# Routed experts with x and h turned by DMA bands and VectorE in place of TensorE transposes, and dense steps taken in pairs

### What is the reference?

```python
# attention, linear: q, k, v are (8, 8, 576, 64)
kv = np.einsum('bhsd,bhse->bhde', k, v)
out = np.einsum('bhsd,bhde->bhse', q, kv)
x = out / sqrt(mean(out * out, -1) + 1e-6) * g_norm      # then (4608, 512)
# dense layer, F1 = 2048
h = x @ w_in
x = (np.maximum(h, 0.0) + alpha * np.minimum(h, 0.0)) @ w_out
# routed experts: E = 8, F2 = 1024, one expert for each row
logits = x @ w_gate
e_idx = np.argmax(logits, axis=1)
gate_w = softmax(logits)[np.arange(N), e_idx]
eom = 1.0 / (1.0 + np.exp(-(x @ w_output_gate)))
for e in range(E):
    mask = e_idx == e
    h = np.maximum(x[mask] @ w1[e], 0.0)
    out[mask] = gate_w[mask, None] * eom[mask, e, None] * (h @ w2[e])
```

### What does the change do?

The dense loop does `hidden(f)`, `hidden(f + 1)`, then `output(f - 2)`, `output(f - 1)`; gT has three buffers instead of two and g32 one instead of two.

On TensorE `h_transpose` and `x_units` are gone, and unit v makes h of unit v + 2 and then y of unit v:

```diff
+                for f in range(0, FC, 2):
                     hidden(t, b, f)
+                    hidden(t, b, f + 1)
                     side(f)
                     if f:
+                        output(t, f - 2)
+                    side(f + 1)
+                    if f:
                         output(t, f - 1)
+                output(t, FC - 2)
                 output(t, FC - 1)
...
-            def h_transpose(u, half):
-                pe.wait_ge(uh_set, 2 * u + half + 3)
-                pe.wait_ge(ut_lo, 2 * u + half + 1)
-                for cc in range(4):
-                    mm = pe.transpose(psO[:, cc * P:(cc + 1) * P], h_sb[:, half, cc * P:(cc + 1) * P], ident[:, :])
-                mm.then_inc(ut_mm, 1)
...
-            def unit(u, r, n, ahead=True):
-                h_transpose(u, 0)
-                h_unit(u, 1)
-                if ahead:
-                    x_units(u + 1, 1 - r, n + r)
-                y_unit(u, 0)
-                h_transpose(u, 1)
-                if ahead:
-                    h_unit(u + 1, 0)
-                y_unit(u, 1)
+                mm.then_inc(uy_mm, 1)
+            def unit(v, r, w=0):
+                h_unit(v + 2, r, 0, v + 1)
+                h_unit(v + 2, r, 1, v + 1)
+                y_unit(v, 0)
+                y_unit(v, 1)
```

The start of the experts on TensorE; after the table is read, the loop runs unit(v) from v = 2 on, and the last two y stand behind it:

```diff
             t = TILES - 1
-            h_unit(0, 0)
+            h_unit(0, 0, 0, -1)
...
                                       ident[:, :])
                 mm.then_inc(y_tr, 1)
-            h_transpose(0, 0)
+            h_unit(1, 1, 0, 0)
...
-            h_unit(0, 1)
-            x_units(1, 1, 0)
-            y_unit(0, 0)
-            h_transpose(0, 1)
+            h_unit(1, 1, 1, 0)
             ranks(t)
...
-            h_unit(1, 0)
-            y_unit(0, 1)
-            unit(1, 1, 0)
-            h_transpose(2, 0)
-            h_unit(2, 1)
-            x_units(3, 1, 1)
-            y_unit(2, 0)
-            h_transpose(2, 1)
+            unit(0, 0)
+            h_unit(3, 1, 0, 2)
             pe.wait_ge(tcol_set, 1)
             for n in range(FIELDS):
                 mm = pe.matmul(psY[0:1, n * COLS:(n + 1) * COLS], tcol[:, n:n + 1], ident[:, 0:COLS],
                                start=True, stop=True)
             mm.then_inc(tab_mm, 1)
-            h_unit(3, 0)
-            y_unit(2, 1)
+            h_unit(3, 1, 1, 2)
+            y_unit(1, 0)
+            y_unit(1, 1)
             pe.wait_ge(tab_set, 1)
-            unit(3, 1, 1)
-            units = pe.value_load(tab[0:1, COUNT, 0:1], min_val=1, max_val=UNITS)
-            over_units(pe, units, unit)
+            done = pe.value_load(tab[0:1, COUNT, 0:1], min_val=N // P - 2, max_val=UNITS - 2)
+            over_units(pe, done, unit)
+            for last in (done, done + 1):
+                y_unit(last, 0)
+                y_unit(last, 1)
```

On GpSimd each tile's rows of y are scattered whole into `sorted_x`, in the order of the experts, with their scale and number in `sorted_m`; the lists and the gathers are gone. ScalarE writes y_sb and h_sb with their columns in bands of 32, so that a row read back by quadrants of partitions can be turned in blocks of 32x32:

```diff
+    rows = nc.dram_tensor("rows", (N, DM), F32).ap()
+    sorted_x = nc.dram_tensor("sorted_x", (SLOTS, DM), F32).ap()
+    sorted_m = nc.dram_tensor("sorted_m", (SLOTS, 2), F32).ap()
+    hs = nc.dram_tensor("hs", (4 * P, F2), F32).ap()
...
+            def fetch_y_again(t):
+                sp.wait_ge(lg_mm, TG * (t + 1))
+                sp.dma_start(y_sb, rows[TILE * t:TILE * (t + 1), :].rearrange("(m p) n -> p m n", p=P)
+                             ).then_inc(y_again, 16)
...
+            def sort_rows(t):
                 pool.wait_ge(slot_set, t + 1)
+                if t < TILES - 1:
+                    pool.wait_ge(y_again, 16 * t + 16)
+                else:
+                    pool.wait_ge(y_set, 3 * t + 6)
+                    pool.wait_ge(x_in[0], 64 * 2)
+                    pool.wait_ge(x_in[1], 64 * 2)
                 pool.sem_inc(pool_passed, 1)
                 for m in range(TG):
-                    pool.indirect_dma_start(lists, bass.IndirectOffsetOnAxis(ap=slot[:, m:m + 1], axis=0),
-                                            meta[:, m, 1:2].bitcast(I32), None).then_inc(listed[m], 16)
+                    pool.indirect_dma_start(sorted_x, bass.IndirectOffsetOnAxis(ap=slot[:, m:m + 1], axis=0),
+                                            y_sb[:, m, :], None).then_inc(x_sorted, 16)
+                pool.wait_ge(meta_set, 2 * t + 2)
+                pool.sem_inc(pool_passed, 1)
                 for m in range(TG):
-                    pool.wait_ge(listed[m], 16 * t + 16)
-                    pool.sem_inc(pool_passed, 1)
-            for t in range(TILES - 1):
...
+                nc.scalar.activation(in_bands(y_sb[:, m, :], CH), psAcc[m][:, :].rearrange("p (c r i) -> p c r i", c=CH, r=4),
+                                     ACT.Copy).then_inc(y_set, 1)
...
+                act.wait_ge(uh_mm, 2 * u + half + 1)
+                if not (isinstance(u, int) and u == 0):
+                    act.wait_ge(h_saved, 16 * u)
+                nc.scalar.activation(in_bands(h_sb, FE)[:, 4 * half:4 * half + 4, :, :],
+                                     psH[half][:, :].rearrange("p (c r i) -> p c r i", c=4, r=4), ACT.Relu
+                                     ).then_inc(uh_set, 1)
```

SyncE's queue loads x, saves h (four slots in DRAM) and fetches it back, in this fixed order:

```diff
+            def load_x(u, r, past):
+                if not (isinstance(past, int) and past < 1):
+                    sp.wait_ge(ux_turned, past)
+                at = offset(u)
+                for quad in range(4):
+                    sp.dma_start(xq[32 * quad:32 * quad + 32, r, :, :],
+                                 sorted_x[bass.ds(at, P), P * quad:P * quad + P].rearrange("(a j) n -> j a n", j=32)
+                                 ).then_inc(x_in[r], 16)
+            def load_meta(u):
+                if not (isinstance(u, int) and u == 0):
+                    sp.wait_ge(scattered, 16 * u)
+                sp.dma_start(umeta[:, :], sorted_m[bass.ds(offset(u), P), :]).then_inc(meta_in, 16)
+            def store_h(u, slot4, past):
+                sp.wait_ge(uh_set, 2 * u + 2)
+                if not (isinstance(u, int) and u < EARLY):
+                    sp.wait_ge(h_back, 64 * past)
+                sp.dma_start(hs[P * slot4:P * slot4 + P, :], h_sb).then_inc(h_saved, 16)
+            def fetch_h(u, slot4):
+                sp.wait_ge(h_saved, 16 * u + 16)
+                if not (isinstance(u, int) and u == 0):
+                    sp.wait_ge(uh_turned, 2 * u)
+                for quad in range(4):
+                    sp.dma_start(hq[32 * quad:32 * quad + 32, :, :],
+                                 hs[P * slot4:P * slot4 + P, 2 * P * quad:2 * P * quad + 2 * P].rearrange(
+                                     "(a j) n -> j a n", j=32)).then_inc(h_back, 16)
             def early_expert(which):
                 return sp.value_load(early[0:1, which:which + 1], min_val=0, max_val=E - 1)
             over_tiles(sp, tile)
             sp.wait_ge(early_set, 4)
-            for n in range(4):
-                load_piece(early_expert(STAR), ORDER[n], n, n)
-            for m in range(TG):
...
-            load_ids(0, 0)
-            load_ids(1, 1)
+            load_expert(early_expert(STAR), 0, 0)
+            sp.wait_ge(x_sorted, 16 * TG * (TILES - 1))
+            sp.wait_ge(m_sorted, 16 * TG * (TILES - 1))
+            load_x(0, 0, -1)
+            load_x(1, 1, 0)
+            load_meta(0)
             load_expert(early_expert(STAR), 1, 4)
-            store_y(TILES - 1)
-            def next_ids(u, r, n):
-                sp.wait_ge(gathered[r], 16 * n + 16)
-                load_ids(u + 2, r)
-            next_ids(0, 0, 0)
-            next_ids(1, 1, 0)
+            load_x(2, 0, 1)
+            load_x(3, 1, 2)
+            store_h(0, 0, -1)
+            sp.wait_ge(lg_mm, TG * TILES)
+            fetch_h(0, 0)
             load_expert(early_expert(SECOND), 0, 8)
-            store_meta(TILES - 1)
+            store_h(1, 1, 0)
+            fetch_h(1, 1)
+            store_h(2, 2, 1)
+            fetch_h(2, 2)
+            sp.wait_ge(x_sorted, 16 * TG * TILES)
+            sp.wait_ge(m_sorted, 16 * TG * TILES)
             sp.wait_ge(tab_set, 1)
-            for m in range(TG):
-                sp.wait_ge(listed[m], 16 * TILES)
-            next_ids(2, 0, 1)
+            load_x(4, 0, 3)
             load_expert(early_expert(SECOND), 1, 12)
-            next_ids(3, 1, 1)
+            load_meta(1)
+            store_h(3, 3, 2)
+            fetch_h(3, 3)
+            load_x(5, 1, 4)
             load_expert(early_expert(THIRD), 0, 16)
-            units = sp.value_load(tab[0:1, COUNT, 0:1], min_val=1, max_val=UNITS)
-            def unit(u, r, n, ahead=True):
-                if ahead:
-                    next_ids(u, r, n)
+            done = sp.value_load(tab[0:1, COUNT, 0:1], min_val=N // P - 2, max_val=UNITS - 2)
+            def unit(v, r, w=0):
+                load_x(v + 4, r, v + 3)
+                load_meta(v)
+                store_h(v + 2, r, v + 1)
+                fetch_h(v + 2, r)
+                u = v + 2
```

(175 more changed lines are left out.)

377 lines of the change are left out of this document (137 added, 240 removed).

### What did one profiled run look like?

How to read it: one execution, slowest core, us unless ns; L and a number is a source line. 1 busy time by engine, 2 the same in 40 slices (tenths; PEclk the granted TensorE clock), 3 DMA queues, 4 the chain that set the end, 5 groups by cost and what they waited for, 6 DMA issues and landing times.

```text
span 1439.3 us, 29283 instructions
## 1 busy us (share of the span) xinstructions
PE 1409.2 (98%) x9239; PEld 1210.8 (84%) x9240; DVE 764.1 (53%) x1876; ACT 490.5 (34%) x1032; POOL 127.1 (9%) x143
## 2 busy tenths in 40 slices
PE   7899999999999999999999999999999999999997
PEld 6788888888888888888888898878888888888885
DVE  4587666666666676666676756652141134344411
ACT  3432333323333323332323222442252244354422
POOL 2000000000000000000000000211111111111111
PEclk9999999999999999999999999999999999999999
DMA  7444242313332213233211113432141124344411
GB/s 218 126 96 100 78 100 79 74 38 99 79 98 80 67 46 100 79 93 85 67 45 45 46 44 70 160 116 84 44 153 47 44 89 155 97 155 157 159 43 33
DMA packets 172329, 129.08 MB, mean 90 GB/s; under 512 B 95099, under 2 KB 135691, under 8 KB 172237
## 3 DMA queue, kind: packets, MB, share of 16 engines
q1 hardware_dynamic: 163676, 105.43, 26.5%
q0 software_dynamic: 7872, 21.09, 4.6%
q10 hardware_dynamic: 688, 1.33, 0.2%
HBM read 100.59 MB, written 28.51 MB: 90 GB/s over the span
## 4 chain that ended last, share of the span: by engine, by line
PE 89%; DMA 3%; DVE 2%; SPq 2%; ACT 2%; issue 1%; POOL 0%; POOLq 0%; ACTq 0%; DVEq 0%
PE psAcc L1493 26%; PE psH L1481 25%; PE psAcc L1618 15%; PE psH L1597 15%; PE psOY L1607 2%; PE psOY L1427 1%; PE psQ L1578 1%; DMA AR<-rows,uid 1%; PE psOY L1389 1%; DMA lists<-meta,slot 1%; SPq L385 1%; SPq L430 1%; PE psOY L1448 1%; DVE W L1085 1%; DMA uid<-lists 1%
## 5 line engine op out<-in xcount | busy, mean ns | idle before, releaser
L1481 PE MATMUL psH<-XG,W 128*128 128x384 f32 x2304 | 434.4, 337 | 4.1 <-DVE W L1087 2.1
L1493 PE MATMUL psAcc<-W,XG 128*128 128x512 f32 x1728 | 436.3, 398 | 0.0
L1481 PEld LDWEIGHTS psH<-XG,W 128*128 128x128 f32 x2304 | 408.9, 188 | 21.2 <-issue 4.7
L1493 PEld LDWEIGHTS psAcc<-W,XG 128*128 128x128 f32 x1728 | 316.5, 188 | 70.2 <-issue 6.9
L784 ACT ACTIVATE XG<-AR 128x128 fp32r<-128x128 f32 (+1 forms) x384 | 132.1, 365 | 531.7 <-DVE AR L1117 529.4
L1597 PE MATMUL psH<-W,XG 128*128 (+1 forms) x996 | 250.4, 400 | 0.1
L1618 PE MATMUL psAcc<-W,XG 128*128 (+1 forms) x984 | 243.5, 396 | 0.0
L1114 DVE TENSOR_SCALAR AR<-psH,acol 128x384 f32<-128x384 f32 x192 | 118.5, 617 | 215.9 <-PE psH L1481 215.4
L1618 PEld LDWEIGHTS psAcc<-W,XG 128*128 128x128 f32 x984 | 182.7, 189 | 37.6 <-issue 0.4
L1597 PEld LDWEIGHTS psH<-W,XG 128*128 128x128 f32 x996 | 180.8, 188 | 37.2 <-DVE W L1095 0.4
L1293 DVE TENSOR_TENSOR XG<-psOY,XG 128x512 fp32r<-128x512 f32 x82 | 56.6, 690 | 218.5 <-ACT XG L842 218.5
(11 more groups left out here) (205 smaller groups left out, 752.3 us busy)
## 6 DMA issues: line engine op xcount, KB each, us to landing
AR<-in_moe_w_dram SPq DMA_DIRECT2D x68, 512.0 KB, 4.6
AR<-in_k_dram SPq DMA_DIRECT2D x16, 576.0 KB, 4.3
rows<-AR SPq DMA_DIRECT2D x36, 256.0 KB, 2.1
AR<-rows SPq DMA_DIRECT2D x132, 64.0 KB, 2.0
AR<-in_v_dram SPq DMA_DIRECT2D x14, 576.0 KB, 5.6
xr<-AR SPq DMA_DIRECT2D x30, 256.0 KB, 4.9
AR<-xr SPq DMA_DIRECT2D x120, 64.0 KB, 2.0
AR<-in_q_dram SPq DMA_DIRECT2D x112, 48.0 KB, 2.2
```

Source lines behind the costliest of these rows:

```text
L1481: mm = pe.matmul(psH[f % 2][:, 0:TILE], w_in_v[:, wp, cc, f * P:(f + 1) * P], xT[:, b, xp, cc, :], start=(cc == 0 and (wp, xp) == PARTS[0] ...
L1493: mm = pe.matmul(psAcc[m][:, :], gT[:, f % 2, gp, m * P:(m + 1) * P], w_out_v[:, wp, f, :], start=(f == 0 and (gp, wp) == PARTS[0]), stop= ...
```

### How long did it take before?

| what | value |
|---|---|
| median of 3 runs | 1445.21 us (1440.66 to 1447.09) |
| the profiled execution, its own time | 1441.11 us |
| its span in the profile | 1439.3 us |
| TensorE matmuls, busy | 1409.2 us (98%) |
| VectorE busy | 764.1 us (53%) |
| ScalarE busy | 490.5 us (34%) |
| GpSimd busy | 127.1 us (9%) |
| VectorE busy, 1060 to 1200 us | 38.84 of 140 us |
| ScalarE busy, 1060 to 1200 us | 51.17 of 140 us |
| dense `hidden` matmuls, 128x384 | 2304, 434.4 us |
| dense `output` matmuls, 128x512 | 1728, 436.3 us |
| TensorE transposes of h, by line, 1060 to 1400 us | 220, 32.9 us |
| TensorE transposes of x, by line, 1060 to 1400 us | 112, 16.7 us |
| scatters of y (one a unit) | 41 |
| VectorE transpose of 128x512 in the dense tiles | 0.70 us |
| VectorE subtraction for a low part of 128x512 | 0.69 us |
| VectorE subtraction for a low part of expert weights, one of four a half | 1.22 us |

### Faster or slower?

Slower: a run takes 2.4% more time than it did.

The change makes the kernel slower: 1479.4 us (median of 4 runs, 1478.1 to 1481.0) against 1444.1 us before; the ratio is 1.0243, with a 95% interval of 1.0223 to 1.0262. The profiled execution took 1479.95 us, its span is 1478.1 us.

What follows compares the result with a forecast made beforehand. TensorE was taken to set the pace in the routed experts. From 1445 us, 54 came off for transposes and 10 + 2 + 2 were added for experts' start, first tile and end: 1405 us, 8 times in 10 between 1388 and 1428.

Steps and rivals of the forecast that it cites:

- The three transposes, 1.3 us a unit, leave the path: Routed experts: two transposes of h and one of x leave TensorE, 1.3 us a unit, 54 us for 41 units.
- h is made two units ahead, some 16 us against a few microseconds for each transfer, so no stall in the steady part: Routed experts: h, stored and fetched again, is ready some 16 us before use, so transfers cause no steady stall.
- VectorE has 5 to 6 us of work in a unit, 5 us more with a split: Routed experts: VectorE works 5 to 6 us in an 11 us unit, about 5 us more where weights are split.
- Pairs of dense steps bring almost nothing: Dense tiles: hidden and output already follow without a gap, 2.08 us after 2.08 us, so pairing gains almost nothing.
- The first tile may lose 2 us: First dense tile: a pair wants its second weight group earlier, which may cost 2 us.
- 10 us are taken back where the experts start: Start of the experts: unit 4 waits for scattered rows, table and load, with fewer finished h; some 10 us lost.
- The other side: Routed experts: fixed order of ScalarE, VectorE and queue adds 2 us a unit, 82 us lost, about 1475 us; slower 0.06.
- the 14 us that the forecast adds for the first tile, the start and the end: Added losses: 2 us first tile, 10 us experts' start, 2 us end, where h has one buffer and two output products follow.

### Why was the prediction wrong?

The change was predicted to take 1405 us (1388 to 1428), 39 us less than before, and it took 1479.4 us, 35 us more. The main cause is a loop through SyncE's queue. Each unit's load of scales, 1 KB, was issued behind loads of expert weights that wait for the split of earlier weights; ScalarE can't evacuate y without the scales, and splits the next weights after that. With the scales' load moved to GpSimd's queue, and nothing else, the kernel took 1452.3 us, 27 us less (29 us by the ratios to the kernel before, 1.0243 and 1.0044).

- "The three transposes, 1.3 us a unit, leave the path": right. With h fetched one pass later, most units without a split came 10.87 us apart, against 12.34 us before, and in the change itself 11.1 to 11.5 us.
- "h is made two units ahead, some 16 us against a few microseconds for each transfer, so no stall in the steady part": this step failed. It added up the lengths of transfers and of engine work, and did not follow the order in which one queue issues them. Here a wait for the split of a piece of weights held back the loads of x and of the scales behind it. (By TensorE's order h is even made four blocks of 5.4 us, 22 us, ahead of its use; it did not help.) In the change the units in which weights are split came 15.8 us and more apart, 16.2 us in the loop that was followed. Two such units and the one behind them make a group of three. Six of these groups took 41.9 to 44.7 us each where 33 had been expected, 259.9 us together in place of 198; this is 62 of the 74 us between forecast and measurement.
- The landing of h was waited for in line on the same queue, as a second and smaller chain. With the store of h put on ScalarE's queue besides, the kernel took 1434.4 us, a ratio of 0.9963 to before; that is 12 us less by the ratios. These two moves turn 2.4% slower into 0.4% faster with the same matmuls, splits and bytes.
- "VectorE has 5 to 6 us of work in a unit, 5 us more with a split": the first is too high. Three turns of 0.70 us and three low parts of 0.69 us are 4.2 us, by the prediction's own figures and by the trace of the change. The second is right (four low parts of weights at 1.22 us). VectorE was busy for 93.16 of the 200 us from 1200 to 1400, and did not set the pace by its own work.
- "Pairs of dense steps bring almost nothing": right. With the steps single again the kernel took 1482.9 us against 1479.4 us, and the intervals overlap.
- "The first tile may lose 2 us": the dense part ended 6.5 us later than before, in one profile each, and all of it was lost in the first 100 us. The wait that was named, for the low parts of dense weights, grew from 2.1 to 11.1 us there (5.0 us with single steps). But neither single steps nor the table's padding issued later brought the end of the dense part forward clearly, so what causes the delay stays open.
- "10 us are taken back where the experts start": too low. From the first expert matmul to the fourth evacuation of y it took 79.3 us against 62.2 before, 17 us more. The first two intervals between outputs of units were 20.3 and 15.8 us; the first group of weight splits falls there, in the same loop. Besides, a store of h issued right behind 2 MB of weights, while rows of the last tile were being scattered, took 11.87 us to land and held up ScalarE, which has one buffer for h; with h stored by ScalarE's queue the first output came 7.8 us earlier (941.3 in place of 949.1 us).
- "The other side": the way named there, that ScalarE, VectorE and the queue in their fixed order make each unit wait 2 us more, at about 1475 us, is what happened, and the mean interval between outputs was 12.92 us, 2.05 us over TensorE's own 10.87; only the waits are not spread over all units. That 1475 lies so near 1479.4 is partly luck: the 2 us had no working, and with the 14 us that the forecast adds for the first tile, the start and the end, the same sum gives 1487. It had been given a chance of 0.06, because the order of the queue was read but never laid out in time with the weight loads in it.

The clock added to the loss. From 1200 to 1400 us, where most units with a split lie, the granted clock had a mean of 0.94 after the change, in between its two levels of 1.2 and 2.4 GHz (full speed), with waits of TensorE there of up to 3.7 us for the low parts of h. Before the change it was 1.00 in the same stretch. The windows of the two kernels:

```profile
1200.00:1400.00 200.00, 167.35 (x661) 130.22 (x662) 93.16 (x119) 76.58 (x117) 13.77 (x14) 0.94 0.61 201
```

```profile
1200.00:1400.00 200.00, 190.14 (x791) 0.99 0.68 216
```

The first is the change (columns: TensorE matmuls, weight loads, VectorE, ScalarE, GpSimd, granted clock, share and rate of DMA). The second is TensorE alone, in the kernel with the scales on GpSimd's queue and h stored by ScalarE's. The busy time of a matmul was 167.35 / 661 = 0.253 us in the first and 190.14 / 791 = 0.240 us in the second; for 661 matmuls the difference is some 8 us, an estimate of what the clock cost in this stretch. The Trainium skill, "TensorE: Matmul & The Clock Gate", section "Part 1: The HAM clock gate", says that the full clock is given to a busy array and half of it to an idle one; the trace agrees in the mean, with 0.94 where the waits are and 1.00 from 1120 to 1160 us, where units had no split. Yet from 1160 to 1200 us, with TensorE busy for 35.66 of 40 us, the clock also stayed at 1.00.

What remains between 1434.4 us and the forecast of 1405 is not settled by a run. In that kernel the 40 intervals between the 41 evacuations of y take 12.07 us on average (941.28 to 1424.02 us), 1.2 us over TensorE's pace of 10.87. In its trace the groups of three units with weight splits take 35.3 to 38.0 us in place of 33, with x and h landing in 5.5 to 6.6 us behind the weights.

### What carries over to other kernels?

When work moves from an engine to DMA, write down the issue order of each queue with its waits, and follow every small load to who needs it: a load behind a wait for the consumer's own later work makes a loop, whose length is the pace, however idle every engine is. Issue a store from the engine that produced the data, and keep queues that must block (weights into a buffer still in use) free of loads that the current unit needs. A prefetch distance in units is worth only what the queue's order leaves of it: moving one fetch a pass later cost 23 us here.

### What did the runs show of the hardware?

- Issue time on SyncE counts. In the change, a pass of its loop without weights took 11.2 us, longer than TensorE's 10.87 us for a unit: four loads of x (1.85 us), one of scales (0.36), a store of h with its landing (2.62), four fetches of h (1.76), and for the rest values read from the table and branches. A value read from the table cost 0.27 and 0.15 us in the chain.
- On SyncE's queue a load of 1 KB of scales took 1.7 us to land (median), and a store of 512 KB 2.6 us. With 512 times the bytes it is only 0.9 us more, so a serial chain with nothing else in flight pays mostly for the number of landings in it. The same 1 KB issued by GpSimd took 2.3 us (median, with the scales alone moved). The Trainium skill, "DMA: Bandwidth & Descriptors", section "Anatomy of one DMA — SWDGE (gpsimd) path", says of a transfer issued by GpSimd that its fixed time of about 2 us is mostly the confirmation that the last byte has landed; the 2.3 us agree with the size, and no run here shows what they consist of.
- Transfers behind 2 MB of weights took longer: 5.5 us for a store of h and 6.6 us for a load of x in the kernel with both moves (1172 to 1196 us, DMA engines busy for 0.78 of the time), against medians of 2.6 and 1.9 us in the change. A store of h where the experts start took 11.87 us in the change.
